# The down-projection's eight blocks of 128 x 512 spread behind all seven products of a pair of slices

## The diff under test

From the third pair on (n >= 2), the four blocks of the odd slice and the four of the even slice form one list, which is handed out one block behind each of products 1 to 6 and two behind product 7. Before, the odd slice's blocks stood behind products 2, 4, 5 and 5, and all four of the even slice behind product 7. Pairs 0 and 1 keep their order. The programs of the other engines are unchanged.

```diff
 EARLIER_BLOCKS = {2: 1, 4: 1, 5: 2}
+SPREAD_BLOCKS = {1: 1, 2: 1, 3: 1, 4: 1, 5: 1, 6: 1, 7: 2}
 EARLIER_BLOCKS_AT_FIRST = {1: 3, 5: 1}
...
             def tile_of_pairs(t, par):
                 for i in range(SLICE_PAIRS):
                     n = pair_number(t, i)
-                    blocks = iter(range(KT))
+                    before = TILES + (n - 1) // SLICE_PAIRS, 2 * ((n - 1) % SLICE_PAIRS), 1
+                    blocks = iter([(*which, j) for which in (earlier(n), before) for j in range(KT)])
+                    table = EARLIER_BLOCKS_AT_FIRST if n == 0 else EARLIER_BLOCKS if n == 1 else SPREAD_BLOCKS
                     for p in range(NP):
                         product(t, i, par, p)
-                        for _ in range((EARLIER_BLOCKS if n > 0 else EARLIER_BLOCKS_AT_FIRST).get(p + 1, 0)):
-                            down_block(*earlier(n), next(blocks))
-                    if n > 0:
-                        before = n - 1
-                        down(TILES + before // SLICE_PAIRS, 2 * (before % SLICE_PAIRS), 1)
+                        for _ in range(table.get(p + 1, 0)):
+                            down_block(*next(blocks))
+                    if n == 1:
+                        down(*before)
```

## The computation

```python
scores = scale * np.matmul(q_c, k_c.transpose(0, 1, 2, 4, 3))
scores = scores - np.max(scores, axis=-1, keepdims=True)
attn = np.exp(scores)
attn = attn / (np.sum(attn, axis=-1, keepdims=True) + 1e-09)
out = np.matmul(attn, v_c)
...
x = _moe_ref(x=x, **moe_kwargs)          # relu(x @ w_in) ** 2 @ w_out
return _moe2_ref(x=x, **moe2_kwargs)

def _moe2_ref(x, w_in, w_out):
    h = x @ w_in
    beta = 1.0
    neg = h <= -beta
    pos = h >= beta
    mid = ~neg & ~pos
    g = np.where(pos, h, np.where(neg, 0.0, (h + beta) ** 2 / (4.0 * beta)))
    return (g @ w_out).astype(np.float32)
```

## Where the time went without the edit

| | |
|---|---|
| time, median of 3 | 1606.09 us (1605.77 to 1606.49) |
| the profiled execution | 1607.47 us, span 1605.6 us |
| TensorE (PE) matmuls busy | 1592.4 us, 99% of the span |
| VectorE (DVE) busy | 1091.9 us, 68% |
| ScalarE (ACT) busy | 762.8 us, 48% |
| GpSimd (POOL) busy | 249.3 us, 16% |
| chain of waits that ended last | PE 98%, DMA 1%, DVE 1% |
| granted TensorE clock | 0.998 |

### Profiler output for the unedited kernel

How to read it: one execution, slowest core, us unless ns; L and a number is a source line. 1 busy time by engine, 2 the same in 40 slices (tenths; PEclk the granted TensorE clock), 3 DMA queues, 4 the chain that set the end, 5 groups by cost and what they waited for, 6 DMA issues and landing times.

```text
span 1605.6 us, 26226 instructions
## 1 busy us (share of the span) xinstructions
PE 1592.4 (99%) x9582; PEld 1325.7 (83%) x9582; DVE 1091.9 (68%) x2044; ACT 762.8 (48%) x1722; POOL 249.3 (16%) x322
## 2 busy tenths in 40 slices
PE   8999999999999999999999999999999999999999
PEld 6888888888888888888887888888888888888887
DVE  5788776666767766653146777777777777777765
ACT  5554444444344444443454454545454545555543
POOL 5644030120404010000441000000000000000000
PEclk9999999999999999999999999999999999999999
DMA  9534132222313121201335353434343433444341
GB/s 197 139 86 122 30 112 54 79 73 67 99 27 112 40 87 27 66 14 46 109 102 164 106 157 106 148 91 155 105 158 105 136 119 116 129 131 132 106 131 53
DMA packets 174508, 162.11 MB, mean 101 GB/s; under 512 B 117280, under 2 KB 123424, under 8 KB 172080
## 3 DMA queue, kind: packets, MB, share of 16 engines
q0 software_dynamic: 44448, 96.54, 20.3%
q1 hardware_dynamic: 127280, 63.26, 14.3%
q10 hardware_dynamic: 2656, 0.66, 0.2%
HBM read 133.17 MB, written 27.26 MB: 100 GB/s over the span
## 4 chain that ended last, share of the span: by engine, by line
PE 98%; DMA 1%; DVE 1%; issue 0%; ACT 0%; POOL 0%; SPq 0%; DVEq 0%; POOLq 0%
PE banks L709 25%; PE banks L705 25%; PE banks L635 24%; PE banks L689 14%; PE banks L692 7%; PE banks L805 1%; PE banks L817 1%; DMA w_in_split<-w_in_sums_split 1%; DMA shared<-in_k_dram 0%; PE banks L646 0%; DVE prob_sum L1310 0%; PE banks L793 0%; DVE score_max L1284 0%; POOL w_out_split L505 0%; DVE prob_sum_inverse L1336 0%
## 5 line engine op out<-in xcount | busy, mean ns | idle before, releaser
L709 PE MATMUL banks<-w_out_split,hidden_split 128*128 128x512 f32 x1728 | 442.9, 392 | 1.1 <-DVE stage L1261 1.1
L705 PE MATMUL banks<-hidden_split,w_out_split 128*128 128x512 f32 x1728 | 419.4, 391 | 0.0
L635 PE MATMUL banks<-x_t_split,w_in_split 128*128 128x512 f32 x1716 | 409.3, 389 | 0.0
L705 PEld LDWEIGHTS banks<-hidden_split,w_out_split 128*128 128x128 f32 x1728 | 323.1, 188 | 68.1 <-issue 0.3
L635 PEld LDWEIGHTS banks<-x_t_split,w_in_split 128*128 128x128 f32 x1716 | 321.9, 188 | 66.8
L709 PEld LDWEIGHTS banks<-w_out_split,hidden_split 128*128 128x128 f32 x1728 | 304.4, 188 | 63.7 <-DVE stage L1261 1.5
L689 PE MATMUL banks<-x_t_split,w_in_split 128*128 128x512 f32 x720 | 263.6, 398 | 2.9 <-DMA w_in_split<-w_in_sums_split 2.9
L1060 ACT ACTIVATE banks<-banks 128x512 f32<-128x512 f32 x144 | 84.6, 587 | 375.6 <-PE banks L635 374.6
L1382 DVE TENSOR_TENSOR hidden_split<-banks,hidden_split 128x512 fp32r<-128x512 f32 x144 | 99.6, 692 | 210.6 <-ACT banks L1065 209.6
L1133 ACT COPY hidden_in_parts<-banks 128x512 f32<-128x512 f32 x288 | 168.9, 586 | 144.3 <-PE banks L692 142.2
L1457 DVE TENSOR_TENSOR hidden_in_parts<-banks,hidden_in_parts 128x512 f32<-128x512 f32 x216 | 149.3, 691 | 86.7 <-ACT hidden_in_parts L1133 57.6
(11 more groups left out here) (101 smaller groups left out, 1389.1 us busy)
## 6 DMA issues: line engine op xcount, KB each, us to landing
w_in_split<-w_in_sums_split POOLq DMA_DIRECT2D x72, 1024.0 KB, 5.5
mlp_out_t<-stage SPq DMA_DIRECT2D x9, 1024.0 KB, 3.9
v_and_probs_t<-mlp_out_t SPq DMA_DIRECT2D x9, 1024.0 KB, 4.9
shared<-in_q_dram SPq DMA_DIRECT2D x68, 128.0 KB, 3.0
shared<-in_k_dram SPq DMA_DIRECT2D x68, 128.0 KB, 3.2
v_and_probs_t<-in_v_dram SPq DMA_DIRECT2D x66, 128.0 KB, 3.1
w_in_sums_split<-stage POOLq DMA_DIRECT2D x16, 512.0 KB, 3.0
out_dram<-stage SPq DMA_DIRECT2D x8, 1024.0 KB, 6.3
```

Source lines behind the costliest of these rows:

```text
L635: last = nc.tensor.matmul(h_ps[:, bank, :], w_in[:, kt, w, cols], x_t[:, par, x, kt, :], start=(kt == 0 and w == HI and x == HI), stop=(kt ...
L705: last = nc.tensor.matmul(acc[:, j, :], w_out[:, of_w, w, cols], hid[:, half, x, :], start=first, stop=end)
L709: last = nc.tensor.matmul(acc[:, j, :], hid[:, half, w, cols], w_out[:, of_w, x, :], start=first, stop=end)
```

## Measured

The kernel now needs 1.8% more time.

The changed kernel takes 1636.2 us (1634.6 to 1636.8) against 1606.3 us beside it: slower by a ratio of 1.0185, 95% interval 1.0173 to 1.0197. The profiled spans differ by 1634.2 - 1605.6 = 28.6 us.

The account below looks back on a forecast made before the run. TensorE was taken to bound the kernel, never waiting, at 10.40 us a pair with no matmul removed; 1606.1 + 17.5 (product 6) + 8 (accumulator) = 1631.6 us, predicted as 1631, range 1618 to 1644.

Parts of the forecast that it names:

- product 6 waits for ScalarE: At bank 4, with one block after product 5: 0.15 to 0.4 us lost per pair, likeliest 0.25; 70 pairs, 17.5 us.
- The second term: Second pair of a tile: the even slice's last block waits for VectorE's old-accumulator copy; about 0.8 plus 0.2 us, eight tiles, 8 us.
- the sum without waits: Pace of TensorE's blocks: 0.70 us in the run of six, 0.68 in twelve; finer mixing gains nothing, at best zero.
- the other waits kept slack: Product 3's bank gets 2.1 instead of 1.4 us; next product 2 follows product 7 after 2.8 us, 0.9 needed.

Follow-up runs that it names:

- both waits repaired: Changed kernel with two blocks behind product 5, none behind 6, and ScalarE and VectorE copying the old accumulator's last two quarters early: 1608.9 us against 1606.0, ratio 1.0018.

## Afterwards

### Why the prediction was right

The change made the kernel slower, 1636.2 us against 1606.3 (ratio 1.0185). The prediction said 1631 us, in a range of 1618 to 1644, with 0.93 for slower.

**The main cause: product 6 waits for ScalarE.** Products 1, 3, 5 and 6 add to one running sum in PSUM bank 4, and ScalarE must have copied it after product 5 before product 6 adds more. Before, two blocks of down-projection stood between them, 1.40 us, and the copy was done 0.79 us in. The change leaves one block, 0.70 us. The prediction put the copy's end 0.09 us after the time at which product 6 was due, added the way of the semaphore and a weight load that can no longer be hidden, and took 0.25 us per pair, 17.5 us in all. The 0.09 were read from rows; the other 0.16 were an estimate with no row behind it. The trace shows 0.145 us in front of product 6 (0.09 and 0.05 from the copy's end to the matmul) and 0.119 us in it, 0.264 in 70 pairs, 18.5 us. The cause is shown three ways: with a second block put back behind product 5 (and none behind 6) the kernel took 1617.2 us; with that one block moved alone, in the old order, 1628.1; and with TensorE's order untouched but the copy narrowed to 256 columns, 1618.8, made twice, 1678.0.

**The weight load.** In the old order the load for product 6 began at 1204.87 us and its matmul at 1205.10. After the wait both begin at 1207.26, 0.05 us after the copy's end, the next load begins 0.11 us later, and the next matmul follows 0.343 us later instead of 0.236, so 0.107 us is the load laid bare. The Trainium skill, page "TensorE: Matmul & The Clock Gate", section "LDWEIGHTS (loading the stationary operand)", gives P / 1.2 ns for a load of P columns, by which 128 columns are an estimate of 107 ns. The 0.107 us lost here agree; the profile's own record of a load is longer, 0.188 us in the mean. The same page of the Trainium skill, section "Architectural detail: the array is 16× 32×32, not 1× 128×128", says that TensorE's queue can pull a weight load ahead of matmuls in flight. The trace agrees where nothing has to be waited for (0.23 us ahead), and shows that here the load does not pass a semaphore wait that stands before it. How early the copy must be follows: with the copy narrowed to 256 columns it ended 0.12 us before product 6 started, and 0.05 us were still lost; with 128 columns it ended 0.24 us before, and no wait for it is in the trace.

**The second term, the accumulator.** In a tile's second pair the last block needs VectorE's copy of the old accumulator, which follows the addition of product 7. Two blocks behind product 7 instead of four bring the last block forward by two. The prediction took 0.8 us of overrun and 0.2 for the restart in eight tiles, 8 us; the trace shows 0.958 us, 7.7 us. With that copy moved ahead of the addition the kernel took 1628.8 us, 7.4 us less, and the waits were gone.

**What the sum left out.** The two terms measure 18.5 + 7.7 = 26.2 of the 28.6 us between the profiled spans. About 2 us are pace: a pair without any wait still takes 10.427 us in the spread order against 10.400. With both waits repaired the kernel took 1608.9 us against 1606.0 (ratio 1.0018, 1.0009 to 1.0027). The prediction said that the sum without waits would be zero at best; it was a little worse. It had read 0.70 us for a block in the run of six matmuls and 0.68 in the run of twelve, and put the difference at nothing. In the kernel with both waits repaired the eight blocks of a pair take 0.037 us more than before and the seven products 0.010 us less. Twelve matmuls in one run take 2.729 us, 0.227 us from start to start after the first, and 512-column matmuls elsewhere come 0.224 to 0.241 us apart, but which property of the order makes that up is not settled.

**What was right for a thin reason.** The prediction held that the other waits kept slack, counting the engines' work from each product. It did not count that ScalarE's copy of the next product 1 stands behind a square that waits for VectorE, which a shorter run behind product 7 brings closer. In the changed kernel the block behind product 1 made up for it: the copy of product 1 is done 0.60 us before product 3 starts (0.62 in the kernel before), less than the 0.69 us that a block lasts. Without that block, with two blocks moved from behind product 7 to behind 6 in the old order, the kernel took 1635.4 us, 21.5 us more than the 1613.9 that the accumulator's wait alone would give; with the copies of products 1 and 3 put ahead of the squares it took 1618.3.

### What to carry to other kernels

Where an engine never waits, moving its work wins nothing by itself (here it cost 0.027 us a pair), and what it adds to one window it takes from another: for each product write down when its bank has to be free and when the slowest reader is done, and include what stands ahead of that reader in its engine's queue. A TensorE wait costs the overrun and, on top, 0.05 us from the copy's end and the weight load that can't be hidden, 0.11 us here, so the copy has to end before the load is due, not just before the matmul is. Busy share hides such waits (99% in both kernels); look at the idle time of the weight loads and at start-to-start times.

### What was not expected of the hardware

- The busy share of the matmuls did not move (99%), while 70 waits, with a loss of 0.264 us each, stood in it. The weight loads' idle time named them: 28.6 us in 70 times, more than the 18.5 us lost, for it counts from the end of the last load.
- ScalarE's copies from PSUM took 0.266, 0.372, 0.479 and 0.587 us for 128, 256, 384 and 512 columns of 128 partitions: 0.107 us for every 128 columns and 0.16 us besides.
- 512-column matmuls come 0.224 to 0.241 us apart in the mixed order and 0.227 in a long run, with operands of the same shapes and no wait. What the spread order lost by pace was 0.027 us a pair, and its cause stays open.
